# Row scatters of the attention stage issued between Pool's softmax operations, their landing counted in two parts

**Trace summary.** How to read it: one execution, slowest core, us unless ns; L and a number is a source line. 1 busy time by engine, 2 the same in 40 slices (tenths; PEclk the granted TensorE clock), 3 DMA queues, 4 the chain that set the end, 5 groups by cost and what they waited for, 6 DMA issues and landing times. The chain is left out here.

```text
span 1493.1 us, 27807 instructions
## 1 busy us (share of the span) xinstructions
PE 1427.1 (96%) x9817; PEld 1286.1 (86%) x9818; DVE 983.1 (66%) x1379; ACT 493.5 (33%) x748; POOL 570.1 (38%) x466
## 2 busy tenths in 40 slices
PE   7878789999999999999999999999998999999996
PEld 4556468878888888888899999999998999999996
DVE  5746564434444444445798888888898877777783
ACT  4656530032000202111454444444454333333331
POOL 1435667079670485251583333333260110011111
PEclk9979999999999999999999999999999999999998
DMA  9954486267651455233344444344475333333330
GB/s 351 398 198 159 150 252 150 71 201 241 180 183 42 140 195 178 99 123 133 139 120 133 128 127 126 117 136 123 147 249 191 123 132 129 131 119 140 140 113 29
DMA packets 141769, 232.74 MB, mean 156 GB/s; under 512 B 11529, under 2 KB 94857, under 8 KB 134161
## 3 DMA queue, kind: packets, MB, share of 16 engines
q1 hardware_dynamic: 104128, 145.50, 29.6%
q10 hardware_dynamic: 26448, 58.12, 11.8%
q0 software_dynamic: 11136, 28.40, 5.6%
HBM read 144.86 MB, written 87.12 MB: 155 GB/s over the span
## 5 line engine op out<-in xcount | busy, mean ns | idle before, releaser
L778 PE MATMUL ps<-wf,xf 128*128 128x256 f32 x3024 | 365.1, 284 | 4.8 <-DVE xf L1819 4.0
L778 PEld LDWEIGHTS ps<-wf,xf 128*128 128x128 f32 x3024 | 364.5, 193 | 5.4 <-DVE xf L1819 2.8
L778 PE MATMUL ps<-xf,wf 128*128 128x256 f32 x2646 | 323.7, 284 | 0.1
L778 PEld LDWEIGHTS ps<-xf,wf 128*128 128x128 f32 x2646 | 319.0, 192 | 0.3 <-ACT cb L1240 0.3
L778 PE MATMUL ps<-weights,xT 128*128 (+1 forms) x1032 | 246.3, 394 | 4.8 <-POOL weights L1961 2.9
L778 PE MATMUL ps<-weights,hT 128*128 (+1 forms) x1032 | 246.1, 394 | 0.8 <-DVE hT L1705 0.8
L778 PEld LDWEIGHTS ps<-weights,xT 128*128 128x128 f32 x1032 | 190.6, 188 | 44.3 <-issue 7.1
L778 PEld LDWEIGHTS ps<-weights,hT 128*128 128x128 f32 x1032 | 190.6, 188 | 39.3 <-issue 1.1
L1961 POOL TENSOR_TENSOR weights<-stage,weights 128x1024 fp32r<-128x1024 f32 x56 | 132.4, 2402 | 163.2 <-ACT weights L1109 163.2
L1109 ACT CAST weights<-stage 128x1024 fp32r<-128x1024 f32 x56 | 57.9, 1051 | 393.6 <-PE ps L778 297.5
L2095 POOL TENSOR_TENSOR h<-h,sg 128x512 f32<-128x512 f32 x72 | 101.1, 1404 | 186.8 <-ACT sg L1254 186.7
(11 more groups left out here) (223 smaller groups left out, 1782.0 us busy)
## 6 DMA issues: line engine op xcount, KB each, us to landing
g_rows<-h SPq DMA_DIRECT2D x144, 256.0 KB, 2.6
raw<-g_rows SPq DMA_DIRECT2D x36, 1024.0 KB, 4.8
stage<-w ACTq DMA_DIRECT2D x53, 512.0 KB, 3.9
w_forms<-fm ACTq DMA_DIRECT2D x16, 896.0 KB, 4.3
x_in<-x_rows SPq DMA_DIRECT2D x43, 256.0 KB
y_rows<-y_sb SPq DMA_DIRECT2D x43, 256.0 KB, 3.0
wf_f<-w_forms SPq DMA_DIRECT2D x11, 896.0 KB, 5.4
q_sb<-qT SPq DMA_DIRECT2D x8, 1152.0 KB, 10.4
```

What stands on the lines that cost most here:

```text
L778: mm = pe.matmul(o, left(a_), right(b_), start=first and n == 0, stop=last and n == 2)
```

**Old kernel.**

- runs: 1485.81 us median of 3 (1484.13 to 1488.77)
- the profiled execution: 1494.96 us, span 1493.1 us, mean granted clock 0.981
- PE busy over the span: 1427.1 us (96%)
- DVE, ACT, Pool busy: 983.1 us (66%), 493.5 us (33%), 570.1 us (38%)
- row scatters: 40, the first issued at 62.6 us, the last at 189.0 us
- software DMA queue (the scatters and gathers): 28.40 MB, 5.6% of 16 engines
- hardware DMA queues (SP, ACT): 145.50 MB, 29.6%, and 58.12 MB, 11.8%

**Task.**

```python
def sm_attn(qq, kk, vv):
    s = scale * np.matmul(qq, kk.transpose(0, 1, 3, 2))
    s = s - np.max(s, axis=-1, keepdims=True)
    a = np.exp(s)
    a = a / (np.sum(a, axis=-1, keepdims=True) + 1e-09)
    return np.matmul(a, vv)
p_packed = sm_attn(p, k, v)           # 32 packed queries per head
out = sm_attn(q, p_packed, p_packed)  # 8 batches x 8 heads x 576 tokens x 64
...
x = out.transpose(0, 2, 1, 3).reshape(4608, 512)
# experts: each row goes to the one of 8 experts with the largest cosine logit
h = np.maximum(x[mask] @ w1[e], 0.0)
out[mask] = gate_w[mask, None] * (h @ w2[e])
...
# gated layer
h = x @ w_in
g = h * (1.0 / (1.0 + np.exp(-h)))
return g @ w_out
```

**Change tried.** Pool issues the five scatters of batch b - 2 between the softmax operations of batch b: row 0 before the first subtraction, row 1 after it, row 2 after the second, rows 3 and 4 after the two weighings. The scatters of the last two batches still follow the loop. The two semaphores become four: rows 0 and 1 of a batch (EARLY_ROWS) count on `scat_a`, rows 2 to 4 on `scat_b`. The copy at k = 0 waits for `scat_a` alone, and the copy at k = 2 waits for `scat_b`. The places that waited for `scat` at the end of attention wait for both, and DVE makes one more number for them.

```diff
+EARLY_ROWS = 2
+LATE_ROWS = TPB - EARLY_ROWS
...
-        scat = [sem(f"scat{par}") for par in range(2)]
+        scat_a = [sem(f"scat_a{par}") for par in range(2)]
+        scat_b = [sem(f"scat_b{par}") for par in range(2)]
...
-            enough = sp.value_load(need[0:1, 0:1], min_val=16 * TPB * (B // 2 - 1), max_val=16 * TPB * (B // 2))
+            enough_a = sp.value_load(need[0:1, 2:3], min_val=16 * EARLY_ROWS * (B // 2 - 1), max_val=16 * EARLY_ROWS * (B // 2))
+            enough_b = sp.value_load(need[0:1, 0:1], min_val=16 * LATE_ROWS * (B // 2 - 1), max_val=16 * LATE_ROWS * (B // 2))
...
-            sp.wait_ge(scat[0], 16 * TPB * (B // 2))
-            sp.wait_ge(scat[1], enough)
+            sp.wait_ge(scat_a[0], 16 * EARLY_ROWS * (B // 2))
+            sp.wait_ge(scat_b[0], 16 * LATE_ROWS * (B // 2))
+            sp.wait_ge(scat_a[1], enough_a)
+            sp.wait_ge(scat_b[1], enough_b)
...
                 if k == 0 and not fresh:
                     act.wait_ge(sq_done, n - TPB)
-                    act.wait_ge(scat[par], 16 * TPB * r)
+                    act.wait_ge(scat_a[par], 16 * EARLY_ROWS * r)
+                if k == EARLY_ROWS and not fresh:
+                    act.wait_ge(scat_b[par], 16 * LATE_ROWS * r)
...
-            dve.tensor_scalar(need[:, 0:1], needf, float(TPB), 16.0 * TPB * (B // 2), ALU.mult, ALU.add)
+            dve.tensor_scalar(need[:, 0:1], needf, float(LATE_ROWS), 16.0 * LATE_ROWS * (B // 2), ALU.mult, ALU.add)
+            dve.tensor_scalar(need[:, 2:3], needf, float(EARLY_ROWS), 16.0 * EARLY_ROWS * (B // 2), ALU.mult, ALU.add)
...
+            def rows_out(b, k):
+                ...
+                landed = scat_a[b % 2] if k < EARLY_ROWS else scat_b[b % 2]
...
             for b in range(B):
+                if b >= 2:
+                    rows_out(b - 2, 0)
                 sub_tokens(b, 0)
+                if b >= 2:
+                    rows_out(b - 2, 1)
                 sub_tokens(b, 1)
+                if b >= 2:
+                    rows_out(b - 2, 2)
                 weigh_tokens(b, 0)
                 weigh_tokens(b, 1)
                 if b >= 2:
-                    rows_out(b - 2)
-            rows_out(B - 2)
-            rows_out(B - 1)
+                    rows_out(b - 2, 3)
+                    rows_out(b - 2, 4)
+            for b in range(B - 2, B):
+                for k in range(TPB):
+                    rows_out(b, k)
```

More of the change, by code:

```diff
@@ L191, in attention_moe_mlp @@
         needf = a.put("needf", [1, 1], F32)
-        need = a.put("need", [1, 2], I32)
+        need = a.put("need", [1, 3], I32)
         steps = a.put("steps", [E, NT + 1], F32)
@@ L463, in _ @@
             pad(1)
-            sp.wait_ge(scat[1], 16 * TPB * (B // 2))
+            sp.wait_ge(scat_a[1], 16 * EARLY_ROWS * (B // 2))
+            sp.wait_ge(scat_b[1], 16 * LATE_ROWS * (B // 2))
             sp.wait_ge(pad0_out, 17)
@@ L1169, in _ @@
             for par in range(2):
-                act.wait_ge(scat[par], 16 * TPB * (B // 2))
+                act.wait_ge(scat_a[par], 16 * EARLY_ROWS * (B // 2))
+                act.wait_ge(scat_b[par], 16 * LATE_ROWS * (B // 2))
             make_forms(0, 0, 4)
@@ L1980, in weigh_tokens @@
                 pool.tensor_tensor(tk_t[g], tk_t[g], inv, ALU.mult).then_inc(a_done, 1)
[L1982 to L1993, removed]
+            def rows_out(b, k):
+                if k == 0:
+                    pool.wait_ge(slot_done, b + 1)
+                    pool.wait_ge(x_kept, TPB * b + (TPB if b < B - 1 else SPLIT))
+                if b == B - 1 and k == SPLIT:
+                    pool.wait_ge(slot_done, B + 1)
+                    pool.wait_ge(x_kept, TPB * B)
+                n, m = TPB * b + k, TOK[k]
+                landed = scat_a[b % 2] if k < EARLY_ROWS else scat_b[b % 2]
+                pool.indirect_dma_start(out=x_rows_d, out_offset=bass.IndirectOffsetOnAxis(ap=slot_u[0:m, n:n + 1], axis=0),
+                                        in_=x_row[b % 2][0:m, k, E:E + DM], in_offset=None).then_inc(landed, 16)
             for b in range(B):
+                if b >= 2:
+                    rows_out(b - 2, 0)
                 sub_tokens(b, 0)
+                if b >= 2:
+                    rows_out(b - 2, 1)
                 sub_tokens(b, 1)
+                if b >= 2:
+                    rows_out(b - 2, 2)
                 weigh_tokens(b, 0)
```

**Forecast.** Attention was taken to be paced by ScalarE's row-buffer copy waiting for scatters, with its time passed on to TensorE-bound experts. 35.7 us saved minus 3.0 for interleaving gave 32.7, from 1485.81 to 1453.1 us; range 1448 to 1466.

**After the run.** The kernel now needs 1.6% less time.

The changed kernel takes 1463.16 us (median of 4 runs, 1461.28 to 1465.37) against 1486.01 us (4 runs, 1484.13 to 1488.77) of the kernel before on the same chip: ratio 0.9842, 95% interval 0.9823 to 0.9862. It is 22.9 us faster; 32.7 were forecast. The time lies inside the range.

What follows compares the result with a forecast made beforehand.

Steps and rivals of the forecast that it cites:

- What bounds it: Expert stages after attention are bound by TensorE, 1277 of 1304 us busy; attention's gain or loss passes on one to one.
- What the waits cost: ScalarE's keep_x copy at k = 0 waits for row scatters; removing these waits and slow clock saves 35.7 us of attention.
- the sum's last one: Whole kernel: the net gain of 32.7 us is subtracted from the median of 1485.81 us, giving 1453.1 us.
- Do the waits go?: Copies at k = 0 no longer wait; at k = 2 only the slowest landing is late, by 0.4 us, counted as nothing.
- What the interleaving costs: Scatters between Pool's softmax operations delay attention 0.5 us in each of six batches: 3.0 us, bounds 0 and 6.
- the pair that I had feared: VectorE's L1442 would overlap Pool's second subtraction; if Pool is held, PE's copy comes 0.9 to 1.0 us late per batch.
- The end of attention: The register load on the sync queue, waiting for batch 6's scatters, is late by 0.2 us at most, counted as nothing.
- Wait at k = 2: Rival: rows 3 and 4 land late, so the wait moves to the k = 2 copy; gain 18, 1468 us, chance 0.12.
- DMA sets the pace: Rival: in batches 3 to 5 PE waits for k, v or q, 17 us a batch; gain about 26, chance 0.05.
- Gain given back: Rival: the gain is lost at the start of the experts (x_in or first weights); 1483 us, chance 0.02.
- Slower: Rival: full DMA rings hold scatters on Pool, hence subtraction, exp and PE; 1492 us at 7 us per batch, chance 0.03.

Runs made afterwards that it cites:

- the second comparison: The changed kernel, unchanged, run again for a second profile and time beside the kernel before: 1465.57 us, ratio 0.9853.
- an ordinary execution: The kernel before, unchanged, profiled a second time: 1485.03 us, beside a median of 1486.19 us of 13 runs.
- order_only: The changed kernel's new order on Pool, but the copy at k = 0 waits for all five scatters again: 1468.86 us, ratio 0.9878 to the kernel before.
- split_only: The kernel before, old order on Pool, with the changed kernel's two counts (k = 0 waits for rows 0 and 1, k = 2 for the rest): 1487.1 us, ratio 1.0001.
- late_scatters: The kernel before with the scatters of batches 0 to 3 moved out of the loop, behind batch 6's: 15.07, then 15.32 to 15.34 us a batch.

**Why the prediction was right, and where it was not.**

*What bounds it.* Right: what attention gained was passed on, 1303.7 us behind it against 1303.9, and 1303.0 to 1307.7 in the other profiles.

*What the waits cost.* For the execution that it was read from, right in the batches and too much at the end. The table above gives 25.8 us for batches 3 to 5 (forecast 26.5), 0.8 for batch 6 (1.2), and from batch 7 to the first tile 6.2 - 1.3 = 4.9 (1.2 + 4.4 + 2.4 = 8.0). 1.2 us came from an earlier start. That the sum came out as 32.7 to the tenth is luck: 4.2 us too much in these terms are made up for by the 3.0 us of interleaving that didn't arise and by that start.

*The step that failed is the sum's last one:* the whole gain of 32.7 us was taken from the median, though that lies 9 us below the profiled execution, and the prediction itself said what would follow if those 9 us were stalls of that execution alone, 23.5. It is 22.9, and 20.6 in the second comparison. The step behind it that failed is the name given to the cause. I took the wait for landings to be what the old order costs. In an ordinary execution that wait is 7.4 us in all, and the batches are long because TensorE's steps arrive late while five scatters are issued. order_only shows it best: it leaves 7.3 us of waits for landings, as many as the old order has, and takes 17.3 us off. split_only, the part of the change that was there for the landings alone, gives nothing.

*Do the waits go?* Yes, all six, at k = 2 too.

*What the interleaving costs.* Forecast 3.0 us; late_scatters puts it at nothing that shows, for 15.33 us a batch is what the loop takes without scatters too. The rest went as worked out. The second subtraction starts at 56.72, 2.3 us behind the first instead of 1.5, and takes 1.17: Pool isn't held. VectorE is:

```profile
57.14 0.79 DVE L1431 TENSOR_SCALAR tk_sum<-tk_sum 128x18 f32<-128x18 f32 x1
58.15 1.16 DVE L1452 TENSOR_TENSOR weights<-stage,weights 128x1024 fp32r<-128x1024 f32 x1
```

The first took 0.18 us in the earlier trace rows and 0.79 under the subtraction (56.72 to 57.89). L1452 then begins behind it and takes its 1.16, so the pair that I had feared never meets. The Trainium skill ("SBUF — State Buffer", Who interferes with whom) has the engine that starts first keep the shared port; the trace agrees, with 0.79 us and an end at 57.93.

*The end of attention.* I called it 0.2 us late at most. The stretch from batch 7's first copy to the first tile came 1.3 us longer than in the first profile and 2.6 longer than in the ordinary one. The scatters of batches 6 and 7 now run together, eight in a row, and PE's last step falls into them: 4.85 us.

*Rivals.* None came true. Wait at k = 2: absent, though the DMA share is 0.98 to 1.03 in three batches. DMA sets the pace: no, PE is busy for 14.8 of 15.3 us. Gain given back: only those 4.85 us. Slower: the longest scatter took 1.14 us.

*Left open.* Why the old order's steps were on time in the first profile and late in the four others that keep the old order in batches 2 to 5, with the same runs of five. Whether TensorE's step is sent late or its matmuls end late can't be told, as their ends are modelled in the trace. Nor why some steps pass inside a run: in the changed kernel PE's ranks of the first three rows of batch 7 reached VectorE at 145.97 us, as the fourth scatter of the run ended, after a wait of only 0.81. Other gaps between scatters than those of these runs weren't tried.

**What to carry to other kernels.**

Profile the old kernel twice where its profiled execution is off the median, and forecast from the one that fits the median; a difference of 9 us was a different stall, not noise. Try not to issue several indirect scatters in a row on Pool while other engines wait for TensorE's steps: put other work between them (17.3 us here), or hold them until the step that matters is through. And when two edits come together, price each alone: here the count that looked like the mechanism was worth nothing without the order.

**What the runs showed of the hardware.**

With five indirect scatters in a row on Pool (four of 128 rows and one of 64), a step of TensorE's that was due 3.3 us before the run's end reached VectorE and SP 1.1 us after it. With four in a row VectorE waited 2.5 us, and with 40 up to 40.65. With two in a row, as in the changed kernel, it didn't wait, but the step isn't on time even there:

```profile
63.04 1.27 PE L598 MATMUL ps<-v_sb,pk_eT 128*64 128x128 f32 x20
```

```profile
65.02 0.33 SPq L404 DMA_DIRECT2D v_sb<-vM  x1
```

SP goes on 0.71 us after it is due (64.31) and 0.76 behind the second scatter, in the next two batches 0.49 and 0.44 after it; without scatters, in late_scatters, it is 0.03. VectorE comes to its copy only at 65.17 and notices nothing. An eighth of the bytes changed nothing. The first profile of the kernel before had none of this: with the same five in a row, SP went on 0.03 to 0.04 us after the step in batches 2 to 4.

The landing of a batch's scatters came from 1.8 us behind the issue of the last one, with no load beside it, to 8.3 us where the loads of a batch were under way. The last one has 64 rows, 128 KB. The Trainium skill ("DMA: Bandwidth & Descriptors", Anatomy of one DMA) fits 2.0 us plus the bytes at 436 GB/s, which makes an estimate of 2.3 us for it. Counted from the start of its issue the trace has 2.7 us with free DMA engines, near that, and 9.2 us in the fullest stretch, which is far from it.
